# Keys and queries loaded step by step, a third score buffer at the start, and one v tile for the last 64 tokens of two batches

### What does this kernel compute?

```python
# attention: each token sees itself and the 63 before it
scores = where(0 <= rel < 64, q @ k.T / 8, -1e9)
x = (softmax(scores) @ v)                       # (B, S, 512), heads side by side
# first part
h = maximum(x @ w_in, 0)                        # (B, S, 1024)
conv_out = sum(conv_w[i] * shift(h, i - 1) for i in range(3))
x2 = (h * sigmoid(conv_out)) @ w_out            # (B, S, 512)
# second part
h2 = maximum(x2 @ w_in2, 0)
u, v2 = h2[..., :512], h2[..., 512:]
v_n = (v2 - mean(v2)) / sqrt(var(v2) + 1e-6)    # over the 512 channels
v_s = w_spatial @ v_n + b_spatial               # over the 576 tokens
out = (u * v_s) @ w_out2
```

### What does the change do?

Keys and queries come from one array in which every step of 64 tokens holds all its keys and then all its queries, 4 KB for each partition and two steps; a single transfer loads two or three steps. x_ps becomes the fourth bank of dense, and double steps 1 and 2 put their scores in dense banks 0 and 1, and 2 and 3, so that scores(2) doesn't wait for the score buffer; TensorE issues scores(3) ahead of transposes(0). The first four v windows go to the space of the convolution buffers, the others to a ring of three. The first double step is normalised by VectorE. The mask shrinks, VectorE blanks it, and GpSimd needs fewer steps to build it. In the first part, the last gated tile of a chunk is split after the first double step of the down stage, and the maximum of that stage's first double step comes before the last gated product. In the second part, batches 0 and 2 make a full fifth v tile whose second half holds the last 64 tokens of batches 1 and 3, which then make four v tiles. The diff, cut to its core:

```diff
-        k_sb = carve(qk, 0, PAIRS, S)
-        q_sb = carve(qk, PAIRS * S, PAIRS, S)
-        v_win = carve(vp, 0, 4, D)
-        prob = carve(vp, 4 * D, 2, HEADS, P)
+        QK = 2 * PAIRS * WINDOW
+        k_sb = carve(qk, 0, NB, QK)[:, :, 0:QK // 2].rearrange("p j (i n) -> p j i n", i=PAIRS)
+        q_sb = carve(qk, 0, NB, QK)[:, :, QK // 2:QK].rearrange("p j (i n) -> p j i n", i=PAIRS)
+        v_ring = carve(vp, 0, 3, D)
+        prob = carve(vp, 3 * D, 2, HEADS, P)
         h_pad = carve(tmp, 0, 3, GW + 2)
         conv = carve(tmp, 3 * (GW + 2), 4, GW)
...
+        V_EARLY = 4
+        v_early = carve(tmp, 3 * (GW + 2), V_EARLY, D)
+        def v_win(g):
+            return v_early[:, g, :] if g < V_EARLY else v_ring[:, (g - V_EARLY) % 3, :]
...
+        v_tail = prob_t[:, 0:HEADS // 2, :].rearrange("p i n -> p (i n)")
...
-        mask = sb("mask", [P, 3, P], BF16)
+        mask = sb("mask", [P, P + WINDOW], BF16)
...
-        dense = pb("dense", [P, 3, 512])
+        dense = pb("dense", [P, 4, 512])
         score = pb("score", [P, 2, 512])
         pt_ps = pb("pt_ps", [P, 2, 512])
-        x_ps = pb("x_ps", [P, 512])
-        x_acc = x_ps[:, :].rearrange("p (i t) -> p i t", i=PAIRS)
-
-
...
-            return dense[:, 0:2, :] if n <= RAMP and n % 2 else score
+            return dense[:, 2 * n - 2:2 * n, :] if n in (1, 2) else score
...
+        V_TILES = [ST - s % 2 for s in range(B)]
+        V_AT = [sum(V_TILES[:s]) for s in range(B + 1)]
+        def v_normed(m):
+            return v_tail if m == ST - 1 else v_norm[:, m % 2, :]
...
-            def load_third(b, r):
-                cols = slice(THIRD * r, THIRD * (r + 1))
-                sp.dma_start(k_sb[:, :, cols], k[b, :, :, cols]).then_inc(qk_third[r], 16)
-                sp.dma_start(q_sb[:, :, cols], q[b, :, :, cols]).then_inc(qk_third[r], 16)
-
-            def load_first(lo, hi, loaded):
-                sp.dma_start(k_sb[:, :, lo:hi], k[0, :, :, lo:hi]).then_inc(loaded, 16)
-                sp.dma_start(q_sb[:, :, lo:hi], q[0, :, :, lo:hi]).then_inc(loaded, 16)
...
+                loaded = v_first if g < V_EARLY else v_loaded[(g - V_EARLY) % 3]
+                sp.dma_start(v_win(g), v[b, window(j), :]).then_inc(loaded, 16)
+            def load_steps(b, first, end, loaded):
+                sp.dma_start(qk[:, QK * first:QK * end], qk_steps[b, :, QK * first:QK * end]).then_inc(loaded, 16)
...
-            load_first(0, P, qk_first)
-            load_first(P, 2 * P, qk_second)
-            load_first(2 * P, 3 * P, qk_rest)
+            load_steps(0, 0, 2, qk_first)
+            load_steps(0, 2, 4, qk_second)
+            load_steps(0, 4, 6, qk_rest)
...
-                free = n if n > RAMP + 1 else n - 1
+                        pe.wait_ge(qk_third[j // 3], 16 * b)
+                free = {1: 0, 2: 0, 3: 1}.get(n, n)
...
-                        if steps[0][1] == 0:
-                            m = mask[rows, 1:3, :].unsqueeze(2).to_broadcast([HD, 2, 2, P])
-                        elif steps[1][1] == 0:
-                            m = mask[rows, 0:2, :].unsqueeze(2).to_broadcast([HD, 2, 2, P])
-                        else:
-                            m = mask[rows, 0, :].unsqueeze(1).to_broadcast([HD, 4, P])
-                        mm(s[c * HD:(c + 1) * HD, h, :], ident_b[rows, :], m, start=True, stop=False,
-                           skip_group_check=True)
+                        if steps[0][1] and steps[1][1]:
+                            m = mask[rows, 0:P].unsqueeze(1).to_broadcast([HD, 4, P])
+                            mm(s[c * HD:(c + 1) * HD, h, :], ident_b[rows, :], m, start=True, stop=False,
+                               skip_group_check=True)
+                            continue
+                        for u, (b, j) in enumerate(steps):
+                            at = 0 if j else WINDOW
+                            m = mask[rows, at:at + P].unsqueeze(1).to_broadcast([HD, 2, P])
+                            mm(s[c * HD:(c + 1) * HD, h, 2 * u * P:2 * (u + 1) * P], ident_b[rows, :], m, start=(u == 0),
+                               stop=False, skip_group_check=True)
                 for u, (b, j) in enumerate(steps):
                     for i in range(2):
...
+                if 2 * n < V_EARLY:
+                    pe.wait_ge(v_first, 16 * 2 * (n + 1))
+                else:
+                    for g in (2 * n - V_EARLY, 2 * n + 1 - V_EARLY):
+                        pe.wait_ge(v_loaded[g % 3], 16 * (g // 3 + 1))
                 if later(n):
                     pe.wait_ge(x_lo, n)
+                else:
+                    pe.wait_ge(exp_half, 1)
                 pe.wait_ge(prob_t_done, n + 1)
...
             scores(2)
+            scores(3)
             transposes(0)
-            scores(3)
             values(0)
             transposes(1)
...
-                    elif f == 1:
-
-                        pe.wait_ge(exp_done, RAMP + 1)
+                    elif f == 0:
+                        pe.wait_ge(exp_done, 3)
...
+                        pe.wait_ge(x2_tail_lo, s // 2 + 1)
+                        pe.wait_ge(v_relud, V_AT[s] + 1)
                     elif s:
-                        pe.wait_ge(v_relud, ST * (s - 1) + (m + 1 if m else ST))
-                    last = product(v_bank(m)[0:rows, :], lambda a, t: xt2[a][:, t, m * P:m * P + rows],
+                        pe.wait_ge(v_relud, V_AT[s - 1] + (ST if m == 0 and s % 2 else m + 1))
+                    last = product(v_bank(m), lambda a, t: xt2[a][:, t, m * P:(m + 1) * P],
                                    lambda a, t: win2[a][:, t, G:2 * G], range(KT), KT)
                     last.then_inc(v_filled, 1)
...
-                for i in range(HEADS):
+                for i in [*range(4, HEADS), *range(4)]:
                     last = nc.scalar.activation(prob[:, n % 2, i, :], score_tile(n, i), ACT.Exp,
                                                 bias=bias[:, n % RING, i:i + 1], scale=SCALE,
                                                 accum_out=denom[:, n % RING, i:i + 1])
+                    if n == 2 and i == HEADS - 1:
+                        last.then_inc(exp_half, 1)
...
-                    if n == RAMP:
-                        split_out(4)
                     x_high(n)
                     if n + 2 < DOUBLES:
                         exponentials(n + 2)
+                    if n == CYCLES[c][0]:
+                        gate_high(c, FT - 1)
                     if n == RAMP:
-                        for t in range(5, FT):
+                        for t in range(4, FT):
                             split_out(t)
             up(NC - 1)
+            gate_high(NC - 1, FT - 1)
...
+                if s % 2:
+                    nc.scalar.activation(vn[0][TAIL:P, ST - 1, :], v_tail[TAIL:P, :], ACT.Copy).then_inc(vn_hi, 1)
...
+                    elif c < NC - 1 and CYCLES[c][0] + 2 < DOUBLES:
+                        softmax_maximum(CYCLES[c][0] + 2)
...
-                        n = FT * c + f - 2
-
-                        dve.wait_ge(gated_hi, n + 1)
-                        vec.tensor_tensor(gated[1][:, f - 2, 0:W], conv[:, n % 4, 0:W],
-                                          gated[0][:, f - 2, 0:W].bitcast(F32), ALU.subtract).then_inc(gated_lo, 1)
+                        gate_low(c, f - 2)
...
+            vec.memset(ident_b[:, :], 0.0)
+            vec.memset(mask[:, :], 0.0).then_inc(blank, 1)
             softmax_maximum(0)
             softmax_maximum(1)
             reciprocals(0)
+            dve.wait_ge(recip_done, 1)
+            vec.tensor_tensor(prob[:, 0, :, :], prob[:, 0, :, :],
+                              recip[:, 0, :].unsqueeze(2).to_broadcast([P, HEADS, P]), ALU.mult).then_inc(prob_done, 1)
             softmax_maximum(2)
...
-                    if n + 2 < DOUBLES:
+                    if i and n + 2 < DOUBLES:
                         softmax_maximum(n + 2)
-                    if n == RAMP:
-                        out_low(2)
                     x_low(n)
                     if n + 1 < DOUBLES:
                         copy_transposed(n + 1)
                     if ending:
                         keep_x2(c, 1)
                         keep_x2(c, 2)
+                    if n == RAMP:
+                        out_low(2)
+                        out_low(3)
                     if n + 2 < DOUBLES:
                         reciprocals(n + 2)
+                    if i == 0:
+                        gate_low(c, FT - 1)
                     if n == RAMP:
-                        for t in range(3, FT):
+                        for t in range(4, FT):
                             out_low(t)
                 keep_x2(c, KT - 1)
             up(NC - 1)
+            gate_low(NC - 1, FT - 1)
             dve.wait_ge(gated_lo, FT * NC)
...
+                if s % 2:
+                    v_low(s, ST - 2)
+                v_tail_low(s)
...
+            def v_tail_low(s):
```

(168 more changed lines are left out.)

51 lines of the change are left out of this document (18 added, 33 removed).

### Where does the old version spend its time?

One profiled execution on the slowest core, in us unless ns is written; L12 is line 12 of the kernel. 1 busy time (PEld: TensorE's weight loads), 2 busy tenths in 40 slices (PEclk: granted clock), 3 DMA queues, 4 the chain that ended last, 5 costly groups with the idle time before them and its releaser, 6 DMA issues.

```text
span 507.2 us, 9380 instructions
## 1 busy us (share of the span) xinstructions
PE 484.4 (96%) x3784; PEld 434.5 (86%) x3784; DVE 264.1 (52%) x482; ACT 253.8 (50%) x665; POOL 92.2 (18%) x159
## 2 busy tenths in 40 slices
PE   3899499999999999999999999999999999999997
PEld 2689399888888888888899989979998899989997
DVE  2579874696549855594369464733063504450030
ACT  3889752786448743784078384154223522262212
POOL 3693113131223123131021110010000100020000
PEclk9799799999999999999999999999999999999999
DMA  8991154012320312004000600001000110002002
GB/s 248 319 314 42 37 164 149 1 41 67 107 80 1 105 56 72 1 24 184 1 3 1 201 0 1 1 0 72 25 0 2 47 48 1 1 0 94 1 0 94
DMA packets 25279, 33.03 MB, mean 65 GB/s; under 512 B 1554, under 2 KB 14866, under 8 KB 25236
## 3 DMA queue, kind: packets, MB, share of 16 engines
q1 hardware_dynamic: 25236, 32.43, 19.2%
HBM read 27.71 MB, written 4.72 MB: 64 GB/s over the span
## 4 chain that ended last, share of the span: by engine, by line
PE 85%; ACT 6%; DVE 5%; issue 1%; DMA 1%; POOL 1%; SPq 0%; ACTq 0%; DVEq 0%
PE dense L407 40%; PE pt_ps L407 10%; PE score L407 10%; PE pt_ps L609 6%; PE score L609 6%; PE x_ps L407 4%; PE x_ps L469 3%; PE pt_ps L453 3%; ACT vp L661 3%; PE score L439 2%; DVE wr L888 1%; DVE tmp L903 1%; PE score L432 1%; DMA qk<-q_t 1%; DVE negmax L854 1%
## 5 line engine op out<-in xcount | busy, mean ns | idle before, releaser
L407 PE MATMUL dense<-xr,wr 128*128 128x512 f32 (+2 forms) x480 | 101.2, 371 | 0.4 <-DVE xr L873 0.4
L407 PE MATMUL dense<-ar,wr 128*128 128x512 f32 (+2 forms) x456 | 99.6, 374 | 1.7 <-DVE wr L888 1.7
L407 PEld LDWEIGHTS dense<-xr,wr 128*128 128x128 f32 x480 | 87.8, 188 | 13.0 <-DVE xr L873 0.6
L407 PEld LDWEIGHTS dense<-ar,wr 128*128 128x128 f32 x456 | 82.3, 188 | 13.2 <-DVE wr L888 2.3
L903 DVE SCALAR_TENSOR_TENSOR tmp<-tmp,taps 128x512 f32<-128x512 f32 (+2 forms) x80 | 57.7, 722 | 23.1 <-ACT tmp L702 21.6
L1129 POOL TENSOR_TENSOR vp<-vp,recip 128x1024 f32<-128x1024 f32 x18 | 34.8, 1932 | 100.9 <-DVE recip L867 100.9
L661 ACT ACTIVATE vp<-score,bias 128x128 f32<-128x128 f32 x128 | 44.9, 381 | 10.2 <-DVE bias L858 9.5
L1204 POOL TENSOR_TENSOR ident<-ident,minus_half 128x1 f32<-128x1 f32 (+1 forms) x20 | 10.9, 547 | 155.5 <-DVE ident L1015 155.5
L694 ACT ACTIVATE tmp<-dense 128x512 f32<-128x512 f32 (+2 forms) x40 | 22.0, 549 | 32.8 <-PE dense L407 32.8
L819 ACT ACTIVATE ar<-vp 128x576 fp32r<-128x576 f32 x16 | 11.0, 686 | 50.1 <-DVE vp L1065 50.1
L407 PE MATMUL dense<-wr,xr 128*128 128x512 f32 x144 | 33.3, 389 | 0.0
(11 more groups left out here) (97 smaller groups left out, 740.4 us busy)
## 6 DMA issues: line engine op xcount, KB each, us to landing
vp<-v_rows SPq DMA_DIRECT2D x36, 256.0 KB, 4.4
out_t<-vp SPq DMA_DIRECT2D x16, 288.0 KB, 2.1
qk<-k_t SPq DMA_DIRECT2D x10, 384.0 KB, 4.1
qk<-q_t SPq DMA_DIRECT2D x10, 384.0 KB, 5.6
x2keep<-w_in SPq DMA_DIRECT2D x2, 1024.0 KB, 7.7
qk<-w_in SPq DMA_DIRECT2D x1, 2048.0 KB, 8.8
x2keep<-w_out SPq DMA_DIRECT2D x1, 1280.0 KB, 10.2
vp<-w_spatial_t SPq DMA_DIRECT2D x1, 1152.0 KB
```

What stands on the lines that cost most here:

```text
L407: last = mm(dst, stationary(a, t), moving(c, t), start=(t == 0 and n == 0), stop=(t == of - 1 and n == 2))
```

### What were the times without the change?

| quantity | value |
|---|---|
| median of three runs | 508.99 us (507.72 to 509.02) |
| profiled execution, time | 508.95 us |
| profiled execution, span | 507.2 us |
| TensorE matmuls busy | 484.4 us, 96% of the span, 3784 instructions |
| VectorE busy | 264.1 us, 52% |
| ScalarE busy | 253.8 us, 50% |
| GpSimd busy | 92.2 us, 18% |
| chain that ended last | TensorE 85%, ScalarE 6%, VectorE 5% |
| granted TensorE clock, mean | 0.987 |

### What did the forecast say?

TensorE was taken to bound the kernel after the first 60 us, a serial chain of scores, maxima and exponentials before; 509.0 - 5.5 - 1.0 - 1.5 - 2.5 = 498.5, called 499.0 us for possible overlap, range 496.0 to 502.5 us.

### Faster or slower?

The edit saved 0.72% of the run time.

The changed kernel takes 503.96 us (median of 12 runs, 502.73 to 506.91) against 508.56 us (median of 12 runs, 507.16 to 509.02). By these medians it is 4.6 us less, where 10 us less was forecast. The twelve runs of the changed kernel fall into two groups: seven took 502.73 to 503.98 us, at a mean granted clock of 0.988 to 0.992, and five took 505.66 to 506.91 us, at 0.979 to 0.983. So the means lie closer together than the medians, 504.62 against 508.32 us, or 3.7 us less; the ratio by all of these runs, 0.9928 with a 95% interval of 0.9913 to 0.9943, is near that of the means.

What follows compares the result with a forecast made beforehand.

Steps and rivals of the forecast that it cites:

- The v tiles: Second part, last 64 tokens of a batch: four twelve-matmul tiles become two, at 2.77 us each, saving 5.5 us.
- The step that all of the removed matmul time counts: After the first 60 us TensorE hardly stands still, so matmul time removed there counts in full.
- The first transfer: Kernel start: one transfer with longer runs for keys and queries, instead of two, saves an issue, estimated at 1.0 us.
- The step that failed: Start: third score buffer, scores(3) before transposes(0), first normalisation off GpSimd; fourth exponentials 1.5 us earlier beyond the first gain.
- the two terms of the start: Start: 1.0 us from the single first transfer and 1.5 us from earlier fourth exponentials, with first up product following.
- The maximum moved ahead at the end of the first up stage: Before scores(6): maximum of double step 5 goes ahead of the last low parts, about 2.5 us earlier, mostly reaching TensorE.
- What was put at nothing: Mask matmuls cut in halves and the new split of the tail columns: no cost seen.
- The strongest way to the other side: Two delays, at down pieces and ahead of spatial products, 5 us each, giving 511 us; chance of slower 0.03.
- Late low parts of w_out: Down stage: low parts of w_out and the last gated tile, later on VectorE, hold up down pieces; 5 us.
- TensorE idle ahead of the spatial products: Second part: the shared v tile's normalisation waits on the tail split and leaves TensorE idle; 5 us.

### Why the forecast had the direction right and the size wrong

The forecast was 499.0 us, with a range of 496.0 to 502.5 us; the kernel takes 503.96 us, 4.6 us less than the 508.56 us of the kernel before. The main cause of the measured gain is the v tile that two batches share: with five v tiles in every batch, and all else of the change kept, the kernel took 508.27 us, no different from before. The main cause of the missing gain is that the fourth scores were put ahead of the first transposes on TensorE: with only these two swapped back the kernel took 500.94 us, inside the forecast range.

- The v tiles were to bring 5.5 us, two tiles of 2.77 us. Direction and place were right; the second part got 4.36 us shorter. The price was read from a full tile; the tile of 64 tokens itself took 2.76 us, so it holds. The missing 1.2 us is what two waits made by the change account for: in the two batches with four tiles, ScalarE has the split of the shared tail to do as well before the first output copy, and TensorE then waits about 0.6 us for that copy, 0.66 us more than before from group to group. With five tiles in every batch these waits were gone. The step that all of the removed matmul time counts overlooked that the copies which free TensorE's banks have to come earlier too. Doing the split behind the copy wasn't tried.
- The first transfer was to save 1.0 us; the first scores start at 4.99 us instead of 5.87 us, 0.88 us. This held. Whether the longer runs or the single issue did it wasn't separated.
- The step that failed: the third score buffer, scores(3) ahead of transposes(0) and the normalisation on VectorE were to bring the fourth exponentials forward by another 1.5 us. They start at 23.36 us instead of 21.98 us. The order was counted as a help, and the transfer that scores(3) need wasn't looked at: it is issued behind 1 MB of w_in and ends at 14.36 us. Before, transposes(0) ran first, at 15.21 us, and scores(3) went on at 17.08 us without a wait for their load. Now TensorE, which works in program order, idles for 4.24 us while the normalised first step is ready at 13.47 us. With the transposes first, these exponentials start at 19.55 us, 2.43 us ahead of the kernel before, which is the 2.5 us that the two terms of the start promised together. With the late transfer issued ahead of w_in instead, the kernel took 501.87 us.
- The idle time costs twice. Filled with matmuls that compute nothing, it left the granted clock at 1.00 from 10 to 32 us, where the changed kernel had 0.50, the level of 1.2 GHz, from about 15 to 29 us; and the way from the fourth scores to the first up product shrank from 18.64 to 14.12 us. That kernel still took 504.23 us: the filler, 6.52 us, was longer than the wait, and 1.20 us were lost again before the second part, with a longer stretch at the low clock near 60 us. The forecast held no term for the clock. The Trainium skill's page TensorE: Matmul & The Clock Gate, section Part 1: The HAM clock gate, says that a hardware monitor sets the clock by how busy the engine has been recently; the filled run agrees.
- The maximum moved ahead at the end of the first up stage was to bring 2.5 us. Counted from the first up product, it starts 2.06 us earlier (23.47 us against 25.53 us), and TensorE's idle before scores(6) went from 5.48 to 3.86 us. The mechanism was right, and the term 0.4 us too high in this trace. With the transposes first, scores(6) came 29.67 us after the first up product, against 31.28 us before: 1.6 us, so 0.9 us too high there. Why the two differ stays open.
- The profiled execution, with its up product 3.12 us later than before, is not the typical one: it is one of the five long runs, and the seven others were at least 1.68 us shorter. The kernel with five v tiles in every batch has the same program up to there; in its trace the first up product is 1.25 us later than before, and the second part starts 254.63 us behind it, 1.63 us less than before. With these two, and the 4.36 us of the second part, the changed kernel should gain 4.7 us (an estimate: -1.25 + 1.63 + 4.36), and the medians show 4.6 us. So the start, which was to give 2.5 us, took about 1.25 us instead. Against the sum of the terms, 10.5 us, 5.9 us are missing: about 3.7 us at the start, 1.2 us at the tiles and 0.9 us at the maximum. How the loss of the start divides between the wait itself and the clock behind it isn't known, and it differs from run to run: the swapped kernel gains 5.0 us over the changed one in the profiled executions (500.66 against 505.66 us) and 3.0 us in the medians.

What was put at nothing cost nothing: the eight half mask matmuls of the first scores took 0.65 us, the four whole ones 0.64 us, and no v tile waited for the new split of the tail columns (0.0 us of idle on its row). The strongest way to the other side had two parts. Late low parts of w_out that hold up the down pieces didn't show: TensorE's waits for them fell from 1.7 to 1.3 us in sum. TensorE idle ahead of the spatial products, for the normalisation of the shared tile, didn't show either: its trace has no wait there. The 511 us named for it doesn't come out of its parts, since 499.0 us and twice 5 us are 509.0 us.

### What carries over to other kernels?

Before an instruction is moved forward on an engine that works in order, look up when each of its inputs lands, the transfers too. A wait that a slower neighbour used to hide becomes the engine's own, and everything behind it inherits it. Where TensorE is on a serial chain, an idle of some microseconds is priced with the lower clock behind it, not alone. And where matmuls are removed from a full stage, check what the other engines have to do before the copies that free TensorE's banks, for the stage gets shorter for them as well.

### What did the runs show of the hardware?

- An idle of 4.24 us up to 14.41 us was followed by about 14 us at 1.2 GHz (15.4 to 29.0 us), though TensorE worked in more than half of it. In the kernel before, an idle of 2.46 us up to 12.79 us was followed by about 7 us (13.5 to 20.3 us). With the transfer ahead of w_in, an idle of 2.08 us up to 11.88 us left the clock at 1.00, and after another of 2.41 us up to 17.06 us it fell near 18 us, for about 7 us. With the transposes first, an idle of 2.63 us up to 13.52 us was followed by a low stretch from 13.5 to 16.9 us only.
- The same program can pay such a wait at different prices. With the start of the changed kernel and five v tiles in every batch, the wait was 2.93 us and the low clock lasted about 10 us (12.7 to 23.0 us). The changed kernel's twelve runs spread over 4.2 us, the four with the wait filled over 0.5 us; that the clock at the start makes this spread is likely, but no trace of a short run of the changed kernel shows it.
- A product of two 128x128 tiles in f32 counts as two matmuls in the profile and took 0.23 us (6.52 us for 28) at the full clock; the same shape as a transpose takes 0.14 us (1.09 us for eight).
